# Softmax over two pieces of keys, each with its own maximum, in a pooled attention kernel

**Profile.** How to read it: one execution, slowest core, us unless ns; L and a number is a source line. 1 busy time by engine, 2 the same in 40 slices (tenths; PEclk the granted TensorE clock), 3 DMA queues, 4 the chain that set the end, 5 groups by cost and what they waited for, 6 DMA issues and landing times.

```text
span 954.8 us, 17742 instructions
## 1 busy us (share of the span) xinstructions
PE 899.7 (94%) x6992; PEld 641.3 (67%) x6992; DVE 451.3 (47%) x960; ACT 451.3 (47%) x1085; POOL 346.0 (36%) x196
## 2 busy tenths in 40 slices
PE   4889999999999999999999789999999999999998
PEld 2556555655555555565555468888888888888897
DVE  2567666666766666676667534332112122111220
ACT  3577777777777777777776432221002101110110
POOL 1466676767675777577756300000000000000000
PEclk9999999999999999999999899999999999999999
DMA  5702311331133113311300050001000100100010
GB/s 140 234 5 73 76 50 28 76 76 50 28 76 75 47 30 76 75 39 38 77 21 7 1 176 1 1 1 45 1 0 1 45 1 1 45 0 1 1 45 23
DMA packets 92306, 42.56 MB, mean 45 GB/s; under 512 B 77632, under 2 KB 83776, under 8 KB 92224
## 3 DMA queue, kind: packets, MB, share of 16 engines
q1 hardware_dynamic: 92224, 41.43, 16.2%
HBM read 36.70 MB, written 4.72 MB: 43 GB/s over the span
## 4 chain that ended last, share of the span: by engine, by line
PE 82%; DVE 8%; issue 5%; ACT 2%; SPq 1%; DMA 1%; POOL 0%
PE s_ps L461 18%; PE o_ps L508 13%; PE s_ps L532 7%; PE s_ps L534 7%; PE s_ps L533 7%; DVE neg_max L698 7%; PE ring L488 5%; PE ring L555 5%; PE ring L554 5%; PE ring L553 5%; PE ring L434 2%; PE o_ps L554 2%; PE o_ps L553 2%; PE o_ps L555 2%; ACT probs L609 2%
## 5 line engine op out<-in xcount | busy, mean ns | idle before, releaser
L409 POOL TENSOR_TENSOR probs<-probs,recip 128x1152 f32<-128x1152 f32 x144 | 302.8, 2107 | 171.0 <-DVE recip L714 171.0
L698 DVE TENSOR_REDUCE neg_max<-s_ps 128x2 f32<-128x576 f32 x288 | 207.5, 754 | 161.4 <-PE s_ps L461 161.4
L461 PE MATMUL s_ps<-kT,qT 64*128 64x288 f32 (+1 forms) x1280 | 200.8, 451 | 29.9 <-ACT probs L609 27.3
L609 ACT ACTIVATE probs<-s_ps,bias 128x576 f32<-128x576 f32 x288 | 210.6, 736 | 15.6 <-DVE bias L705 10.8
L617 ACT ACTIVATE pT<-ring 128x512 f32<-128x512 f32 (+1 forms) x288 | 125.4, 437 | 147.8 <-PE ring L488 147.8
L461 PEld LDWEIGHTS s_ps<-kT,qT 64*128 64x128 f32 (+1 forms) x1280 | 92.3, 179 | 130.8 <-ACT probs L609 106.4
L508 PE MATMUL o_ps<-pT,v 128*64 128x320 f32 (+1 forms) x1152 | 167.3, 417 | 0.6 <-ACT pT L617 0.6
L647 ACT ACTIVATE t_sb<-s_ps 128x1024 f32<-128x1024 f32 x36 | 36.9, 1026 | 254.0 <-PE s_ps L534 253.8
L740 DVE CAST g_hi<-t_sb 128x1024 fp32r<-128x1024 f32 x36 | 25.0, 694 | 270.3 <-PE ring L555 262.2
L532 PE MATMUL s_ps<-x_hi,w_in_hi 128*128 128x512 f32 (+1 forms) x320 | 119.4, 373 | 8.3 <-DVE w_in_lo L723 5.3
L534 PE MATMUL s_ps<-x_hi,w_in_lo 128*128 128x512 f32 (+1 forms) x320 | 118.9, 372 | 0.0
(11 more groups left out here) (45 smaller groups left out, 754.4 us busy)
## 6 DMA issues: line engine op xcount, KB each, us to landing
v<-in_v_dram SPq DMA_DIRECT2D x32, 288.0 KB, 4.0
q_raw<-in_q_dram SPq DMA_DIRECT2D x16, 512.0 KB, 3.7
k_raw<-in_k_dram SPq DMA_DIRECT2D x64, 80.0 KB, 2.5
k_raw<-in_k_dram SPq DMA_DIRECT2D x64, 64.0 KB, 2.5
w_in_raw<-in_moe_w_in_dram SPq DMA_DIRECT2D x8, 512.0 KB, 8.1
w_out_raw<-in_moe_w_out_dram SPq DMA_DIRECT2D x8, 512.0 KB, 5.7
out_dram<-o_sb SPq DMA_DIRECT2D x16, 256.0 KB, 2.3
q_tail<-in_q_dram SPq DMA_DIRECT2D x32, 32.0 KB, 3.4
```

What stands on the lines that cost most here:

```text
L409: pool.tensor_tensor(probs[r % N_P][:], probs[r % N_P][:], recip[:, r % 4:r % 4 + 1].to_broadcast([PART, S]), ALU.mult).then_inc(p_ready, 1)
L461: last = pe.matmul(dst, qT[p % 2][rows, q_cols(g, n)], kT[p % 2][rows, k_cols(g, half, j)], start=True, stop=True)
L609: act.activation(probs[r % N_P][:].rearrange("p (a c) -> p a c", a=2)[:, :, j * PW:(j + 1) * PW], scores_of(j), ACT.Exp, bias=bias[:, r % ...
L698: dve.reduce_max(neg_max[:, r % 2, 2 * j:2 * j + 2], scores_of(j), axis=AX.X, negate=True).then_inc(max_done, 1)
```

**Old kernel.**

| what | us |
|---|---|
| median of 3 runs (952.54 to 956.75) | 954.7 |
| the profiled execution | 956.57 |
| its span | 954.8 |
| PE busy in the span | 899.7 (94%) |
| ACT busy | 451.3 (47%) |
| DVE busy | 451.3 (47%) |
| POOL busy | 346.0 (36%) |
| PE busy between 300 and 400 us | 95.5 of 100 |
| ACT, DVE, POOL busy there | 73.6, 68.5, 67.8 |

**Reference program.**

```python
def _attn_ref(q, k, v):                       # (4, 8, 1152, 64)
    q_pool = q.reshape(B, H, S // 2, 2, D).mean(axis=3)
    scores = scale * np.matmul(q_pool, k.transpose(0, 1, 3, 2))
    scores = scores - np.max(scores, axis=-1, keepdims=True)
    attn = np.exp(scores)
    attn = attn / (np.sum(attn, axis=-1, keepdims=True) + 1e-09)
    return np.matmul(attn, v)

def _moe_ref(x, w_in, w_out):
    h = x @ w_in
    return (h * np.tanh(log1p(exp(h)))) @ w_out
```

**Modification.** Each piece of 576 keys is reduced to its own negated maximum, and its exponential takes this as its bias. VectorE still forms the minimum of the two (`low`), and a small ScalarE exponential of it makes the factor `shrink` by which each piece is too large. VectorE multiplies the two pieces' sums by it ahead of the row's sum, and GpSimd multiplies it with the reciprocal into `factor` and scales each piece by its own factor, in one multiplication with a four-dimensional pattern. Buffers and semaphores are renamed to suit.

```diff
-        neg_max = place("neg_max", [PART, 2, 4])
-        bias = place("bias", [PART, 2])
+        neg_max = place("neg_max", [PART, 4, 2])
+        low = place("low", [PART, 4])
+        piece_sum = place("piece_sum", [PART, 4, 2])
+        shrink = place("shrink", [PART, 4, 2])
         row_sum = place("row_sum", [PART, 4, 3])
+        factor = place("factor", [PART, 2, 2])
...
             def normalize(r):
                 pool.wait_ge(recip_done, r + 1)
-                pool.tensor_tensor(probs[r % N_P][:], probs[r % N_P][:],
-                                   recip[:, r % 4:r % 4 + 1].to_broadcast([PART, S]), ALU.mult).then_inc(p_ready, 1)
+                pool.tensor_tensor(factor[:, r % 2], shrink[:, r % 4], recip[:, r % 4:r % 4 + 1].to_broadcast([PART, 2]),
+                                   ALU.mult).then_inc(factor_done, 1)
+                pool.wait_ge(factor_done, r + 1)
+                pieces = probs[r % N_P][:].rearrange("p (a j c) -> p a j c", a=2, j=2)
+                by = factor[:, r % 2].unsqueeze(1).unsqueeze(3).to_broadcast([PART, 2, 2, PW])
+                pool.tensor_tensor(pieces, pieces, by, ALU.mult).then_inc(p_ready, 1)
...
             def exps(r, j):
+                act.wait_ge(max_done, 2 * r + j + 1)
                 if j == 0:
-                    act.wait_ge(bias_ready, r + 1)
                     if r >= N_P:
                         act.wait_ge(turned[2], r - N_P + 1)
                     if r >= 4:
-                        act.wait_ge(sum_done, r - 3)
+                        act.wait_ge(weighed, r - 3)
                 act.activation(probs[r % N_P][:].rearrange("p (a c) -> p a c", a=2)[:, :, j * PW:(j + 1) * PW],
-                               scores_of(j), ACT.Exp, bias=bias[:, r % 2:r % 2 + 1],
-                               accum_out=row_sum[:, r % 4, j:j + 1]).then_inc(exp_done, 1)
+                               scores_of(j), ACT.Exp, bias=neg_max[:, r % 4, j:j + 1],
+                               accum_out=piece_sum[:, r % 4, j:j + 1]).then_inc(exp_done, 1)
+
+            def shrinks(r):
+
+                act.wait_ge(low_done, r + 1)
+                if r >= 4:
+                    act.wait_ge(p_ready, r - 3)
+                act.activation(shrink[:, r % 4], neg_max[:, r % 4], ACT.Exp, bias=low[:, r % 4:r % 4 + 1],
+                               scale=-1.0).then_inc(shrink_done, 1)
...
                     exps(step, 0)
                     exps(step, 1)
+                    shrinks(step)
...
             def max_piece(r, j):
                 dve.wait_ge(s_full, 2 * (2 * r + j + 1))
-                dve.reduce_max(neg_max[:, r % 2, 2 * j:2 * j + 2], scores_of(j), axis=AX.X,
-                               negate=True).then_inc(max_done, 1)
+                if j == 0 and r >= 4:
+                    dve.wait_ge(shrink_done, r - 3)
+                dve.reduce_max(neg_max[:, r % 4, j:j + 1], scores_of(j), axis=AX.XY, negate=True).then_inc(max_done, 1)
 
             def max_tile(r):
                 dve.wait_ge(max_done, 2 * r + 2)
-                if r >= 2:
-                    dve.wait_ge(exp_done, 2 * (r - 1))
-                dve.tensor_reduce(bias[:, r % 2:r % 2 + 1], neg_max[:, r % 2, :], AX.X, ALU.min).then_inc(bias_ready, 1)
+                dve.tensor_reduce(low[:, r % 4:r % 4 + 1], neg_max[:, r % 4], AX.X, ALU.min).then_inc(low_done, 1)
 
             def sum_tile(r):
 
                 dve.wait_ge(exp_done, 2 * r + 2)
+                dve.wait_ge(shrink_done, r + 1)
+                dve.tensor_tensor(row_sum[:, r % 4, 0:2], piece_sum[:, r % 4], shrink[:, r % 4],
+                                  ALU.mult).then_inc(weighed, 1)
+                dve.wait_ge(weighed, r + 1)
                 dve.reduce_sum(sums[:, r % 4:r % 4 + 1], row_sum[:, r % 4, :], axis=AX.X).then_inc(sum_done, 1)
```

More of the change, by code:

```diff
@@ L206, in pooled_attention_mish_ffn @@
         qp_full, q_done = sem("qp_full"), sem("q_done")
-        s_full, max_done, bias_ready, exp_done = sem("s_full"), sem("max_done"), sem("bias_ready"), sem("exp_done")
-        sum_done, recip_done, p_ready = sem("sum_done"), sem("recip_done"), sem("p_ready")
+        s_full, max_done, low_done, exp_done = sem("s_full"), sem("max_done"), sem("low_done"), sem("exp_done")
+        shrink_done, weighed, sum_done, recip_done = sem("shrink_done"), sem("weighed"), sem("sum_done"), sem("recip_done")
+        factor_done, p_ready = sem("factor_done"), sem("p_ready")
         turned = [sem(f"turned{i}") for i in range(3)]
```

**After the run.** Run time went down by 0.82%.

| what | before | after |
|---|---|---|
| median, us | 954.25 (4 runs, 952.54 to 956.75) | 946.66 (4 runs, 946.15 to 946.95) |
| profiled execution, us | 956.57 | 946.78 |
| its span, us | 954.8 | 945.0 |
| DVE, ACT, POOL busy, us | 451.3, 451.3, 346.0 | 507.9, 467.0, 377.2 |
| PE busy, us | 899.7 | 890.8 |

The ratio is 0.9918 with a 95% interval of 0.9895 to 0.9941: 7.6 us faster, 0.8%.

A forecast was written before the change was run, and what follows sets the result against it. TensorE's stream was taken to bound most tiles, the softmax chain two or three in nine. 954.7 less 6.4 us gave about 948.5 us; with 1 us kept back for added waits, 949.5 us, range 938 to 961.

The forecast's parts named there:

- A small gain, since the copy stands ahead of the exponential: On in-order ScalarE, the copy of turned probabilities precedes the exponential: a bias-limited tile gains 0.18 us, a copy-limited one nothing.
- The size of it: Two bias-limited tiles and a smaller one in nine on the chain: about 0.4 us a period, 6.4 us over 16.
- TensorE's own stream as the limit in most tiles: In most tiles of about 3.5 us TensorE's stream limits; in two or three of nine the softmax chain does.
- GpSimd just inside the tile: GpSimd's multiplication at 2.9 us, with the small product and the query sums' share, takes about 3.5 us a tile.
- 1 us in all for added waits: Over the whole kernel, 1 us of the forecast gain was kept back for waits the change adds.
- The small exponential on ScalarE costs nothing: On ScalarE, about 0.2 us added, after which the copy still had 0.69 us idle ahead, so no cost.

**Why the prediction was right, and which of its steps were not.**

**The main cause.** The kernel got 7.6 us faster (954.25 to 946.66 us), in the main because the first exponential of a tile starts on the maximum of its own piece. With only that start put back to where it was, behind the minimum of both pieces, the changed kernel took 956.75 us: the early start is worth 10.1 us, and the rest of the change costs 2.5 us (3 us against the 953.7 us of the runs made beside it). About 2 us of the gain is likely a difference in the start of the kernel, as said below.

**A small gain, since the copy stands ahead of the exponential: right, and shown.** The prediction read two distances from the start of ScalarE's copy to the start of the exponential, 0.71 us where the bias was late and 0.53 us where it was not, and took the difference, 0.18 us, as all that a tile can win. After the change the distance is 0.50 us in the tiles read, so a tile can win 0.21 us, and the two that had 0.71 us and weren't held by TensorE won 0.21 and 0.22 us. With the copy moved behind the exponentials the changed kernel took 930.1 us; the kernel before, in that same order, took 954.1 us. The split is thus worth 24 us where nothing stands ahead of the exponential and 7.6 us where the copy does, and moving the copy is worth nothing without the split.

**The size of it: too small, and netted by luck.** The prediction counted two tiles in nine at 0.18 us and a smaller one, 0.4 us a period. In the changed kernel with GpSimd's query sums issued two tiles earlier, so that nothing waits for them, the period of nine tiles was 31.35 us against 31.99 us before: the early start wins 0.64 us a period. Two tiles won 0.21 and 0.22 us, and three more 0.09, 0.07 and 0.05 us; in these the exponential had started 0.58 or 0.54 us after the copy, which the two tiles read for the prediction had not shown.

**TensorE's own stream as the limit in most tiles: too strong.** With the copy behind the exponentials, TensorE had the same work and six tiles of the nine were shorter than before the change, by 0.14 to 0.86 us; two stayed within 0.05 us, and one waited for the query sums. So in most tiles the wait for the exponential, and not TensorE's stream, set the time.

**GpSimd just inside the tile, and 1 us in all for added waits: wrong.** The four-dimensional multiplication took 2.11 us, as the plain one did, and not up to the 2.9 us allowed for it; the estimate from the query sums' rate, two tensors in and 2.48 ns an element, didn't carry over to a product with a broadcast factor. But the prediction weighed GpSimd by its load in a tile, 3.5 us, and load was not the question. The query sums, once in nine tiles, had 0.33 us to spare in the trace of before (they ended at 314.06 us and TensorE used them at 314.39 us). Counted from the scores of the period's first tile, they ended 0.57 us later after the change, 0.45 us of it by the small product on GpSimd and the small one on VectorE ahead of it, and TensorE waited 0.36 us a period. Issued two tiles earlier, they left the chain, and the kernel took 943.2 us: 3.4 us had been taken back. So 0.34 us net a period, 4.8 us over 14, came near the 0.4 us less 1 us in all of the prediction by two errors of opposite sign. The 5.2 us forecast and the 7.6 us measured differ by the start and the end of the kernel, which follow.

**The small exponential on ScalarE costs nothing: right.** It took 0.30 us and not 0.2 us, and ScalarE still had at least 0.60 us idle ahead of the copy. This was read from the trace and not tried alone.

**The start, which the prediction had no term for.** In the profiled execution of before, eight score matmuls took 2.29 us up to 44 us and 1.48 us from 46 us on; in that of after the slow ones end by 29 us. The lower rate is taken here for that of TensorE's lower clock level, 1.2 GHz, the higher for that of 2.4 GHz. The column of the granted clock reads 1.00 over both stretches, so only the durations tell it. The first nine tiles took 37.9 us before and 32.3 us after, but 33.6 us in the profiled execution of the kernel before with ScalarE's order changed, which is tile for tile the same later on: how long the lower level lasts differs from one execution to the next, and most of those 5.6 us is not the change's. What TensorE did ahead of the rise: before, it was idle 0.4 to 1.5 us in nearly each tile; after, it had run from 24.5 to 29 us almost without a gap. But the kernel before with ScalarE's order changed had idle times like those of before (TensorE was busy for 9.4 of the 13 us from 15 to 28 us in both), and yet its score matmuls ran at the fast rate from 28.4 us on, so the gaps alone don't account for it. With TensorE given extra transposes in the first tiles, the kernels took 951.8 and 946.0 us: 5.8 us apart in the place of 7.6 us, so about 2 us of the measured gain is likely this start, a size which the spread of the runs keeps from being a firm number. The Trainium skill, on its page TensorE: Matmul & The Clock Gate, under "What's actually happening", says that the slow clock is the default and that activity releases it. The trace agrees as to the first part, with 2.29 us for the first score matmuls of the kernel; the second these runs leave open.

**The end, also without a term.** From the last tile's scores to the end of the span it took 425.8 us before and 427.0 us after. TensorE's wait for the first low parts of the weights (`w_in_lo`) grew from 5.3 to 6.3 us on the page. VectorE, which makes them, took longer for the three while GpSimd finished its last tiles:

```profile
538.60 3.48 DVE L723 TENSOR_TENSOR w_in_lo<-w_in_raw,w_in_hi 128x1024 fp32r<-128x1024 f32 x3
```

```profile
526.84 5.40 DVE L744 TENSOR_TENSOR w_in_lo<-w_in_raw,w_in_hi 128x1024 fp32r<-128x1024 f32 x3
```

The first line is the timeline of VectorE before, the second that of after. The added work brings it, and not the early start: the three took 5.40 us also in the changed kernel with the first exponential put back, and TensorE's wait is 6.3 to 6.4 us in all five kernels with the split and 5.2 to 5.3 us in the three without. That GpSimd's last multiplications are what holds VectorE is argued from the overlap and was not tried.

**What to carry to other kernels.**

Before pricing an earlier start, read what stands ahead of the freed instruction in its engine's own order: the time from that neighbour to it, in the tiles where the wait binds and where it doesn't, gives the gain, and moving the neighbour as well may be worth more than the change by itself (24 us against 7.6 us here; moving it alone gave nothing). For an engine with idle time, don't ask whether the added work fits its load; ask of each of its rarer results how long before its use it ends. And compare start-up stretches apart from the steady periods, since one execution's start can make more of a difference than the change does.

**What the runs showed of the hardware.**

The new product on VectorE, 128x2 elements, took 0.15 us in most tiles and up to 1.46 us in others. The timeline of VectorE after:

```profile
300.27 0.15 DVE L728 TENSOR_TENSOR row_sum<-piece_sum,shrink 128x2 f32<-128x2 f32 x1
...
303.60 0.91 DVE L728 TENSOR_TENSOR row_sum<-piece_sum,shrink 128x2 f32<-128x2 f32 x1
```

The long one started while GpSimd ran its query sums, two equal operations in 2.50 us from 303.23 us; the first of them ends at about 304.5 us, and the product ended at 304.51 us. VectorE's small reductions beside it stayed at 0.16 us. The Trainium skill, on its page SBUF — State Buffer, under "Who interferes with whom", says that a VectorE instruction with two inputs in SBUF contends with a GpSimd instruction that reads SBUF, that the shared ports are an exclusive lock, and that the order of issue decides who is blocked. The trace agrees, with 0.91 us against 0.15 us. The mean of this product between 100 and 500 us is 0.39 us, so the added work on VectorE is more than its size tells; VectorE had idle time for it in most tiles, and no run took it away alone.

The granted clock, over stretches of the kernel before (first) and of it with the extra transposes (second), in the column ahead of the last two:

```profile
10.00:20.00 10.00, 6.17 (x24) 4.04 (x24) 3.17 (x6) 3.56 (x9) 0.00 (x0) 1.00 0.49 130
```

```profile
10.00:20.00 10.00, 6.24 (x35) 4.33 (x33) 3.34 (x7) 3.40 (x8) 0.66 (x1) 0.83 0.61 153
```

Before, it reads 1.00 where the matmuls run at their slow rate (2.29 us for eight), and with the filling, where some run at the fast rate, it reads 0.83. A slow stretch from the start on did not show in this column; one that followed a fast stretch did.
